# A kernel of attention and two expert layers: key pieces rounded in another order, unread products at the start, and one turn moved up

## The edit

- TensorE starts with seven products of a tile of ones with itself that nothing reads; the tile of ones is set first on GpSimd.
- ScalarE rounds the first key piece ahead of the feature weights, and the third right behind the embedding's square root, ahead of the first features.
- VectorE makes the low part of the feature weights behind the embedding's squares and the first piece's low part; TensorE waits for it only ahead of the first product that reads it.
- The embedding's scale is made in step 4 of VectorE's loop and no longer in step 1.
- The turn of the third tile for the last layer lies in the middle of the last but one tile's second expert product, and no longer behind it; its split lies ahead of the copy of that product.

```diff
@@ gpsimd
+            nc.gpsimd.memset(one_f[:, :], 1.0).then_inc(ones_set, 1)
             nc.gpsimd.memset(vs[:, :, 0:1], 1.0)
             nc.gpsimd.memset(vs[:, :, 2 * VC - 1:2 * VC], 1.0).then_inc(pads_set, 1)
             nc.gpsimd.memset(vm[:, :, :, :], 1.0)
             nc.gpsimd.memset(ident[:, :], 1.0).then_inc(pads_set, 1)
-            nc.gpsimd.memset(one_f[:, :], 1.0).then_inc(ones_set, 1)
@@ tensor: project
                     nc.tensor.matmul(into, low, wbh[:, :], start=False, stop=False)
+                    if s == 0 and i == 0:
+                        pe.wait_ge(w_lo, 1)
                     nc.tensor.matmul(into, high, wbl[:, :], start=False, stop=True).then_inc(projected, 1)
@@ tensor
-            def keep_busy(count):
+            def keep_busy(count, ones=ident):
                 for _ in range(count):
-                    nc.tensor.matmul(pj[0][:, 0, :], ident[:, :], ident[:, :], start=True, stop=True)
+                    nc.tensor.matmul(pj[0][:, 0, :], ones[:, :], ones[:, :], start=True, stop=True)
             pe.wait_ge(ones_set, 1)
+            keep_busy(7, one_f)
             pe.wait_ge(emb_sq, 1)
             nc.tensor.matmul(ke[:, 0:KD * 2 * E], one_f[:, :], esq[:, :], start=True, stop=True).then_inc(emb_sums, 1)
             pe.wait_ge(wh_set, 1)
-            pe.wait_ge(w_lo, 1)
@@ tensor: expert_down
                 for k in range(KF):
+                    if t == TILES - 2 and k == KF // 2:
+                        turn_y(2, 2, 16, False)
@@ tensor: expert stage
                     expert_down(t - 1)
-                if t == TILES - 1:
-                    turn_y(2, 2, 16, False)
                 turn_hidden(t)
@@ scalar
             act.dma_start(wbd[:, :], w_bd).then_inc(w_in, 16)
+            k_high(0)
             act.wait_ge(w_in, 16)
             nc.scalar.copy(wbh[:, :], wbd[:, :]).then_inc(wh_set, 1)
-            k_high(0)
             k_high(1)
             act.wait_ge(emb_norm, 1)
             nc.scalar.activation(esc[:, 1], esc[:, 0], ACT.Sqrt).then_inc(scale_set, 1)
+            k_high(2)
@@ scalar: loop
-            split = 2
+            split = 3
@@ vector
-            dve.wait_ge(w_in, 16)
-            dve.wait_ge(wh_set, 1)
-            nc.vector.tensor_tensor(wbl[:, :], wbd[:, :], wbh[:, :], ALU.subtract).then_inc(w_lo, 1)
             dve.wait_ge(emb_in, 16)
             ...                                  # the embedding's squares, the first piece's low part
+            dve.wait_ge(w_in, 16)
+            dve.wait_ge(wh_set, 1)
+            nc.vector.tensor_tensor(wbl[:, :], wbd[:, :], wbh[:, :], ALU.subtract).then_inc(w_lo, 1)
@@ vector: loop of the attention stages
-                if s == 1:
+                if s == 4:
                     dve.wait_ge(scale_set, 1)
@@ vector: loop of the expert stage
                     split_y(1)
+                    split_y(2)
                 y_copy(t - 1)
-                if t == TILES - 1:
-                    split_y(2)
```

## What the kernel has to compute

```python
def _attn_ref(q, k, v, w_phi):                  # 4 batches, 8 heads, 576 tokens, 64 wide; 128 features
    def phi(x):
        proj = np.einsum('bhsd,df->bhsf', x, w_phi)
        proj = proj - np.max(np.abs(proj), axis=-1, keepdims=True)
        return np.concatenate([np.exp(proj), np.exp(-proj)], axis=-1)
    q_p, k_p = (phi(q), phi(k))
    kv = np.einsum('bhsf,bhsd->bhfd', k_p, v)
    z = np.sum(k_p, axis=2)
    num = np.einsum('bhsf,bhfd->bhsd', q_p, kv)
    den = np.einsum('bhsf,bhf->bhs', q_p, z)[..., None] + 1e-06
    return (num / den)

def _moe_ref(x, expert_emb, tau, w1, w2):       # 2304 tokens of 512, 8 experts, 1024 hidden
    xn = x / (np.linalg.norm(x, axis=-1, keepdims=True) + 1e-06)
    en = expert_emb / (np.linalg.norm(expert_emb, axis=-1, keepdims=True) + 1e-06)
    logits = xn @ en.T / tau
    expert_idx = np.argmax(logits, axis=1)
    ...                                          # gate_w: the softmax's value at the chosen expert
    for e in range(E):
        mask = expert_idx == e
        h = np.maximum(x[mask] @ w1[e], 0.0)
        out[mask] = gate_w[mask, None] * (h @ w2[e])

def _moe2_ref(x, w1, w2, w3, w_out):            # 512 to 768 to 512
    h = np.maximum(np.maximum(x @ w1, x @ w2), x @ w3)
    return (h @ w_out)
```

## Baseline

| | us |
|---|---|
| median of three runs | 815.85 |
| lowest and highest run | 813.71, 817.2 |
| the profiled execution's time | 813.32 |
| its span in the trace | 811.6 |
| TensorE busy (matmul) | 785.9 (97%) |
| VectorE, ScalarE, GpSimd busy | 358.4, 261.7, 300.1 |
| TensorE idle until the embedding's squares were there | 5.3 |

### Profiler output for the unedited kernel

One profiled execution on the slowest core, in us unless ns is written; L12 is line 12 of the kernel. 1 busy time (PEld: TensorE's weight loads), 2 busy tenths in 40 slices (PEclk: granted clock), 3 DMA queues, 4 the chain that ended last, 5 costly groups with the idle time before them and its releaser, 6 DMA issues.

```text
span 811.6 us, 16710 instructions
## 1 busy us (share of the span) xinstructions
PE 785.9 (97%) x6378; PEld 710.4 (88%) x6378; DVE 358.4 (44%) x697; ACT 261.7 (32%) x527; POOL 300.1 (37%) x277
## 2 busy tenths in 40 slices
PE   6999999988999999999999999999999999999996
PEld 6998998977888888888888888999989999899994
DVE  5665689997444444444444453221312213122120
ACT  7796777752311244222222400111111211112111
POOL 3462354515885479644444971000010000100001
PEclk9999999999999999999999999999999999999999
DMA  4747264315780377133344420201010010100000
GB/s 140 231 136 227 88 176 145 100 54 158 261 251 31 127 268 250 62 126 129 121 156 153 169 66 24 69 27 40 14 52 27 27 39 13 52 0 13 27 1 39
DMA packets 54406, 82.98 MB, mean 102 GB/s; under 512 B 9089, under 2 KB 30721, under 8 KB 53569
## 3 DMA queue, kind: packets, MB, share of 16 engines
q1 hardware_dynamic: 39712, 39.12, 15.6%
q10 hardware_dynamic: 10608, 31.59, 10.9%
q0 software_dynamic: 4016, 11.29, 4.4%
HBM read 65.98 MB, written 16.01 MB: 101 GB/s over the span
## 4 chain that ended last, share of the span: by engine, by line
PE 90%; DMA 3%; DVE 3%; issue 2%; ACT 1%; SPq 1%; POOLq 0%; POOL 0%; ACTq 0%; DVEq 0%
PE up L811 9%; PE up L813 9%; PE up L812 9%; PE hp L755 6%; PE yp L780 6%; PE yp L778 6%; PE hp L757 6%; PE yp L779 6%; PE hp L756 6%; PE nd L636 4%; PE kv L584 3%; PE ht L765 2%; PE op L827 2%; PE op L829 2%; PE op L828 2%; PE qt L618 2%
## 5 line engine op out<-in xcount | busy, mean ns | idle before, releaser
L441 POOL TENSOR_TENSOR w<-raw,w 128x512 fp32r<-128x512 f32 x144 | 181.3, 1304 | 81.6 <-ACT w L948 81.5
L948 ACT CAST w<-raw 128x512 fp32r<-128x512 f32 x144 | 80.9, 621 | 188.0 <-DMA raw<-w 162.6
L525 POOL DMA_INDIRECT out<-os_,tag_s x18 | 17.5, 972 | 298.8 <-ACT os_ L1050 298.8
L811 PE MATMUL up<-yh,w 128*128 128x384 f32 x288 | 96.9, 337 | 0.9 <-DVE yl L1391 0.9
L1421 DVE TENSOR_TENSOR m<-up,m 128x384 f32<-128x384 f32 x36 | 20.1, 558 | 174.3 <-PE up L813 174.3
L813 PE MATMUL up<-yh,w 128*128 128x384 f32 x288 | 96.5, 335 | 0.0
L812 PE MATMUL up<-yl,w 128*128 128x384 f32 x288 | 96.4, 335 | 0.0
L1035 ACT COPY m<-up 128x384 f32<-128x384 f32 x36 | 17.2, 479 | 211.0 <-PE up L813 211.0
L755 PE MATMUL hp<-w,xh 128*128 (+1 forms) x200 | 80.1, 401 | 1.3 <-DVE xl L1298 1.3
L778 PE MATMUL yp<-w,hh 128*128 (+1 forms) x200 | 80.4, 402 | 0.0
L780 PE MATMUL yp<-w,hh 128*128 (+1 forms) x200 | 78.5, 393 | 0.0
(11 more groups left out here) (225 smaller groups left out, 1629.1 us busy)
## 6 DMA issues: line engine op xcount, KB each, us to landing
raw<-w ACTq DMA_DIRECT2D x24, 1024.0 KB, 7.2
raw<-w SPq DMA_DIRECT2D x8, 1024.0 KB, 7.2
ys<-yo SPq DMA_DIRECT2D x25, 256.0 KB, 3.0
raw<-wx ACTq DMA_DIRECT2D x6, 1024.0 KB, 7.3
kr<-kx SPq DMA_DIRECT2D x24, 192.0 KB, 4.0
vs<-v SPq DMA_DIRECT2D x24, 192.0 KB, 3.9
qr<-qx SPq DMA_DIRECT2D x18, 256.0 KB, 3.7
xd<-xo SPq DMA_DIRECT2D x18, 256.0 KB, 2.8
```

The lines of the kernel that those rows point to most:

```text
L441: nc.gpsimd.tensor_tensor(half(m, LO)[:, cols], fetched(m)[:, cols], half(m, HI)[:, cols], ALU.subtract).then_inc(w_low, 1)
L811: nc.tensor.matmul(into, up_weight(HI, fm, k, j), yh[odd][:, k, :], start=k == 0, stop=False)
L948: nc.scalar.copy(half(n, HI)[:, cols], fetched(n)[:, cols]).then_inc(w_hi, 1)
```

## A guess before measuring

The prediction took TensorE, busy for 97% of the span, to bound the kernel. Its terms, -1.3 - 0.7 + 0.6 - 0.9 = -2.3 us, gave 813.5 us, with 811.0 to 816.2 us as the range.

## Measured

The kernel needs nearly the same time, 0.42% less.

| | before | after |
|---|---|---|
| median, us (10 runs each) | 814.69 | 811.74 |
| lowest and highest | 812.97, 818.5 | 810.38, 815.83 |
| the profiled execution | 813.32 | 813.70 |
| its span | 811.6 | 812.0 |

The two medians differ by 2.95 us. The ratio of after to before, estimated over all the runs, is 0.9958 (95% interval 0.994 to 0.9975): 3.4 us less, between 2.0 and 4.9. The measured 811.74 us is inside the predicted range (811.0 to 816.2 us), and the gain is somewhat more than the 2.3 us forecast. The profiled execution of after is one of its longer ones, 2.0 us over its median, so the two spans can't simply be subtracted. The stages have to be compared one by one.

A forecast was written before the change was run, and what follows sets the result against it.

The forecast's parts named there:

- The third key piece: At the start, rounding it right after the square root removes TensorE's 1.31 us wait before 11.51 us: -1.3 us.
- The first piece and the unread products: At the start, earlier rounding (some 0.4 us sooner) and an early full clock, mostly not cashed behind a table load: -0.7 us together.
- The scale in step four: The embedding's scale holds VectorE 1.4 us where TensorE soon needs its centred tile, with about 0.8 us to spare: +0.6 us.
- Start in sum: The start's terms together: 1.3 and 0.7 us gained, less 0.6 us for the scale, 1.4 us net.
- The key loads behind the first expert weights: In the key stage, a 7.01 us load should move forward with TensorE's products, though part of the 1.4 us may be lost.
- The turn: End of the expert stage: moving it removes TensorE's 0.89 us wait for a token tile's low part, at unchanged own cost: -0.9 us.

## Afterwards

### Why the prediction was right in its sum and where its steps missed

The change made the kernel some 3 us faster: 2.95 by the medians (814.69 to 811.74 us), 3.4 by the ratio of 0.9958 (interval 0.994 to 0.9975). The prediction said 2.3 us less, 813.5 us, with 811.0 to 816.2 us as the range, and gave 0.81 to "within 0.5%". The direction and the range were right, and so was that the change stays within 0.5%. The main cause, shown by the runs, is the order in which ScalarE rounds the key pieces, the third one above all: it is worth 1.2 us. The moved turn comes second with 1.07 us. Two terms of the sum were wrong: the charge of 0.6 us for the scale, which measured nothing, and the worth of the first piece and the unread products, which was smaller than 0.7 us; the first of these errors makes the forecast smaller than what was measured. Steps are counted from 0, and "step 4" means the start of TensorE's first projection of that step: 14.42 us before, 12.78 after.

- **The third key piece.** The prediction took off the 1.31 us that TensorE waits before the projection at 11.51 us. The wait for this piece's low part is gone (the projection starts at 9.23 us). With only this piece rounded earlier, step 4 came 1.26 us sooner, and 0.96 us was left two steps later. Without the unread products, step 4 came at 12.68 us with the piece early and at 13.90 with it late, 1.22 us apart. With everything else of the change and the piece late, the kernel took 816.19 us and was 2.8 us behind the whole change in that step (a fall of the clock, below, has a part in that). The size was right. The times on the way were not: the rounding began at 7.23 us for the forecast 6.6, and the low part was there at 8.81 for 8.1.
- **The first piece and the unread products.** The prediction had 0.7 us for the two together. The first piece first, the weights' low part later and the scale's new place, without the early third piece and without the unread products, brought 0.53 us together. The early clock made no gain that the medians show: without the unread products the kernel took 811.85 us (ratio to the kernel before 0.9954, for 0.9958 with them), and step 4 was at 12.68 us, for 12.78 and 12.51 in two kernels with them, though the first projections ran at 1.2 GHz (0.41 us each for 0.28). Measured from the first exponential on, which moves with the landing of the second key piece, step 4 came 3.74 us later with the unread products and 4.05 without, so some 0.3 us may be theirs. The reason that most is not cashed is the one that the prediction named, the table load of the exponential; but it ends at 8.6 to 9.0 us, for the forecast 8.1, because the rounding of the third piece (0.50 us) now lies ahead of it. In the kernel before it ended at 8.09 and the first exponential waited 0.74 us more for its centred tile.
- **The scale in step four.** The prediction charged 0.6 us for it. It cost nothing that the trace shows: the two turns of TensorE's loop around it take 4.01 and 3.63 us before and after alike (projections at 14.42, 18.43 and 22.06 us before, 12.78, 16.79 and 20.42 after). This term failed, because it carried over the 1.4 us that the scale took in step one. In step four it took 0.63 us. In step one its last operation took 1.00 us and ended within 0.1 us of a subtraction of GpSimd; in step four, with GpSimd idle, it took 0.22. The Trainium skill, "SBUF — State Buffer", section "SBUF: two separate sides", says that an operation of VectorE with two SBUF inputs and a GpSimd operation that reads SBUF take turns at a shared port pair, whoever starts first holding it for its whole instruction. The trace agrees: 1.00 and 1.02 us beside a GpSimd subtraction in two kernels, 0.22 us without one in two others.
- **Start in sum.** The prediction had 1.4 us net (1.3 and 0.7, less 0.6). The three kernels with the whole order of the new start were 1.65, 1.91 and 1.75 us ahead at VectorE's reduction of key step 6 (the third of them without the unread products). The 0.3 to 0.5 us above the forecast are in the main the 0.6 us of the scale that never came, less what the first piece and the clock fell short of 0.7.
- **The key loads behind the first expert weights.** The prediction feared that part of the gain may be lost there. In the profiled execution of the change it looked just so: 1.65 us ahead at 18 us, 0.08 at 41 us. But that is the chance of one execution, as far as these traces show. The kernel with only the turn moved, whose start is untouched, lost 1.6 us in the same place, the one with only the start changed kept 1.70 of 1.91 us, and the whole change without the unread products was 2.19 us ahead at 39 us, for 1.75 at 18. That the gain survives on the whole rests on the ten executions of each kernel, whose medians are 2.95 us apart.
- **The turn.** Turning the last layer's third input tile in the middle of an earlier product was to save 0.9 us, the wait for what the prediction calls the last token tile; it is this third tile, which was turned and split too late. All five kernels with the moved turn took 1.06 to 1.07 us less from the first ReLU of VectorE to the first maximum of the last layer (296.90 or 296.91 us for 297.97), and the wait of 0.89 us was gone; with the turn put back the wait was back. With the turn alone moved the kernel took 814.78 us for 815.85, ratio 0.9986 (interval 0.9965 to 1.0007). This step was right and a little small; what the further 0.17 us is was not followed up.

By the traces the change is worth 1.65 to 1.91 us at the start and 1.07 us at the turn, 2.7 to 3.0 us. The medians differ by 2.95 us, and the interval of the ratio, from 2.0 to 4.9 us, holds this; nothing in the traces of these stages calls for a further cause.

That the profiled execution of the change shows none of it in its span (812.0 us for 811.6) has two causes: it lost 1.57 us between key steps 6 and 16, where the key loads are behind the expert weights, and a fall of TensorE's clock to half (1.2 GHz) from 188.69 to 192.10 us took 1.69 (0.39 us ahead at query step 60, 1.30 behind at the first ReLU). The Trainium skill, "TensorE: Matmul & The Clock Gate", section "HAM oscillation — how this bites in real kernels", describes a clock that falls back where TensorE waits for transfers between its products. Here the fall followed waits of 0.74 and 0.99 us between two stages, but the waits alone don't explain it: the trace of the kernel before has them too, 0.75 and 0.99 us, and no fall.

Whether the unread products invite such falls stays open. The fall at the first expert tile, worth 1.5 to 1.7 us, came in the three traces of kernels that have them and in none of the five that don't. But a fall near 79 us came in one kernel of either kind, and the ratios with and without them (0.9958 and 0.9954) do not differ.

### What to carry to other kernels

Where a queue of short jobs feeds the first steps, give the front of the queue to the piece that the next engine will wait for, and not to the one that arrives first; here one rounding moved ahead of a table load was worth more (1.2 us) than a full clock four microseconds earlier (0.3 us at most). A warm-up pays only if nothing slower stands behind it, and a long wait behind it can lose the clock again: check what gates the first consumer. And when a change is worth 0.3%, compare traces stage by stage, over several executions, before a loss in one of them is called the change's own.

### What the runs showed of the hardware

- A small operation of VectorE with two inputs from SBUF took 1.00 us instead of 0.22 when GpSimd's subtraction of a key piece ran beside it, and ended 0.08 us behind it.
- An early full clock can be lost again, and in the one execution that shows it this was worse than none. With unread products and a late third piece TensorE waited 2.57 us, and from 0.12 us before that wait's end the clock was at half for 3.41 us. From the end of the wait to the first projection of step 4 it took 4.37 us, for 2.92 in the same kernel without unread products, which was 1.66 us ahead there. Without them a wait of 1.56 us in the same place was followed by no fall.
- In all eight traces TensorE waits 0.7 to 1.1 us and then 0.99 us ahead of the first expert tile. Within or right behind these waits its clock fell to half in three traces and in five it did not; the fall cost 1.5 to 1.7 us.
- Two executions with the same instructions up to there differ by 1.6 us within 20 us, where key loads of 192 KB queue with 1 MB transfers of weights (step 16 at 41.13 and 42.72 us with step 6 at 19.45 and 19.42).
